# Row numbers of GpSimd's indirect transfers, read from the table instead of from one-column copies

**Profile.** How to read it: one execution, slowest core, us unless ns; L and a number is a source line. 1 busy time by engine, 2 the same in 40 slices (tenths; PEclk the granted TensorE clock), 3 DMA queues, 4 the chain that set the end, 5 groups by cost and what they waited for, 6 DMA issues and landing times.

```text
span 1277.2 us, 20420 instructions
## 1 busy us (share of the span) xinstructions
PE 1210.4 (95%) x7357; PEld 1089.5 (85%) x7358; DVE 504.4 (39%) x833; ACT 397.4 (31%) x765; POOL 153.2 (12%) x184
## 2 busy tenths in 40 slices
PE   4999559999999879999999999999999999999998
PEld 4898439989989859999999999988888899999997
DVE  5999763443444242232233233234334224223321
ACT  5667414554544331121122122123222112112111
POOL 3455522232232100000000000000000000000000
PEclk9999769999999879999999999999999999999999
DMA  8777222344244233011011011011001101300000
GB/s 302 258 249 256 74 78 87 135 142 142 86 164 169 75 130 99 26 50 50 1 50 49 0 49 49 0 50 51 1 1 50 50 1 50 123 0 0 25 25 25
DMA packets 50964, 102.86 MB, mean 81 GB/s; under 512 B 7184, under 2 KB 32784, under 8 KB 50784
## 3 DMA queue, kind: packets, MB, share of 16 engines
q1 hardware_dynamic: 42304, 84.28, 19.2%
q0 software_dynamic: 3520, 10.82, 2.7%
q10 hardware_dynamic: 5088, 7.08, 1.6%
HBM read 87.42 MB, written 14.75 MB: 80 GB/s over the span
## 4 chain that ended last, share of the span: by engine, by line
PE 91%; DVE 3%; DMA 2%; issue 1%; ACT 1%; SPq 1%; POOL 0%; ACTq 0%; DVEq 0%; POOLq 0%
PE bank L763 11%; PE bank L765 11%; PE bank L764 11%; PE bank L778 10%; PE bank L780 10%; PE bank L779 10%; PE bank L672 3%; PE bank L684 3%; PE bank L686 3%; PE bank L685 3%; PE bank L674 3%; PE bank L673 3%; PE bank L695 2%; PE bank L580 1%; PE bank L563 1%; PE bank L589 1%
## 5 line engine op out<-in xcount | busy, mean ns | idle before, releaser
L997 ACT ACTIVATE act_hi<-bank 128x512 fp32r<-128x512 f32 x192 | 114.9, 598 | 583.6 <-PE bank L765 583.6
L778 PE MATMUL bank<-w_hi,act_hi 128*128 128x384 f32 x768 | 258.5, 337 | 0.0
L780 PE MATMUL bank<-w_hi,act_lo 128*128 128x384 f32 x768 | 258.1, 336 | 0.0
L779 PE MATMUL bank<-w_lo,act_hi 128*128 128x384 f32 x768 | 258.1, 336 | 0.0
L763 PE MATMUL bank<-xt_hi,w_hi 128*128 128x512 f32 x576 | 228.2, 396 | 2.9 <-DVE xt_lo L1419 2.9
L764 PE MATMUL bank<-xt_lo,w_hi 128*128 128x512 f32 x576 | 227.8, 396 | 0.0
L765 PE MATMUL bank<-xt_hi,w_lo 128*128 128x512 f32 x576 | 227.8, 395 | 0.0
L1446 DVE SCALAR_TENSOR_TENSOR act_lo<-bank,act_hi 128x512 fp32r<-128x512 f32 x192 | 132.2, 689 | 163.8 <-ACT act_hi L997 163.8
L778 PEld LDWEIGHTS bank<-w_hi,act_hi 128*128 128x128 f32 x768 | 144.4, 188 | 1.1
L779 PEld LDWEIGHTS bank<-w_lo,act_hi 128*128 128x128 f32 x768 | 144.4, 188 | 0.9
L780 PEld LDWEIGHTS bank<-w_hi,act_lo 128*128 128x128 f32 x768 | 144.4, 188 | 0.0
(11 more groups left out here) (188 smaller groups left out, 1359.6 us busy)
## 6 DMA issues: line engine op xcount, KB each, us to landing
inputs<-qka SPq DMA_DIRECT2D x24, 512.0 KB, 4.0
w_raw<-w1a SPq DMA_DIRECT2D x8, 1536.0 KB, 6.9
w_raw<-w2a SPq DMA_DIRECT2D x8, 1536.0 KB, 6.5
w_raw<-w1b SPq DMA_DIRECT2D x8, 1536.0 KB, 6.4
w_raw<-w2b SPq DMA_DIRECT2D x8, 1536.0 KB, 6.6
inputs<-gated SPq DMA_DIRECT2D x24, 256.5 KB, 2.7
vin<-v SPq DMA_DIRECT2D x24, 256.0 KB, 4.2
x_rows<-x_sb ACTq DMA_DIRECT2D x24, 192.0 KB, 2.3
```

Source lines behind the costliest of these rows:

```text
L778: pe.matmul(o, act_hi[:, f, r], w2_hi[:, f, :], start=(f == 0), stop=False)
L779: pe.matmul(o, act_hi[:, f, r], w2_lo[:, f, :], start=False, stop=False)
L780: last = pe.matmul(o, act_lo[:, f, r], w2_hi[:, f, :], start=False, stop=(f == FT - 1))
L997: act.activation(act_hi[:, f, :], d_h[f % BANKS][:, :], ACT.Relu).then_inc(dh_hi, 1)
```

**Old kernel.**

| what | value |
|---|---|
| time, median of 3 runs | 1276.92 us (1276.18 to 1277.35) |
| profiled execution, its own time | 1278.89 us |
| its span | 1277.2 us |
| TensorE busy | 1210.4 us (95%) |
| VectorE busy | 504.4 us (39%) |
| ScalarE busy | 397.4 us (31%) |
| GpSimd busy | 153.2 us (12%), 184 instructions |
| chain that ended last | TensorE 91%, VectorE 3%, transfers 2%, GpSimd 0% |
| 0 to 175 us (attention, routing) | TensorE busy 130.16 us |
| 175 to 446 us (sparse tiles) | TensorE busy 266.07 us of 271, GpSimd 69.69 |
| 446 to 457 us (between the stages) | TensorE busy 2.21 us of 11 |
| 457 to 1277 us (dense stage) | TensorE busy 811.93 us of 820 |

**Task.**

```python
def _moe_ref(x, expert_emb, tau, w1, w2):            # N, D, E, F = 3072, 384, 8, 1024
    ...
    expert_idx = np.argmax(logits, axis=1)
    ...
    gate_w = probs[np.arange(N), expert_idx]
    for e in range(E):
        mask = expert_idx == e
        h = np.maximum(x[mask] @ w1[e], 0.0)
        out[mask] = gate_w[mask, None] * (h @ w2[e])

def reference(**kwargs):
    attn_out = _attn_ref(**attn_kwargs)
    x = np.ascontiguousarray(attn_out.transpose(0, 2, 1, 3)).reshape(B * S, H * D)
    x = _moe_ref(x=x, **moe_kwargs)
    return _moe2_ref(x=x, **moe2_kwargs)              # four experts, every token through each
```

**Change tried.** The three one-column tiles for row numbers and four semaphores go away. Each indirect transfer takes its 128 row numbers straight from a column of the table, where before GpSimd copied the column, waited for its own copy and incremented another semaphore. Columns are now chosen by a constant, so GpSimd's loops over pairs of tiles are written out. The waits for other engines and the order of the transfers are the same.

```diff
@@ -165,8 +165,6 @@
         slow_sum = sb(early, "slow_sum", [P, E1 + 1])
         bad_i = sb(early, "bad_i", [1, 1], I32)
         ones_f = sb(early, "ones_f", [P, P])
-        gather_idx = [sb(early, f"gather_idx{j}", [P, 1], I32) for j in range(2)]
-        scatter_idx = sb(early, "scatter_idx", [P, 1], I32)
         xg = [sb(early, f"xg{j}", [P, MODEL]) for j in range(2)]
         xg_hi = sb(early, "xg_hi", [P, MODEL], F32R)
         xg_lo = sb(early, "xg_lo", [P, MODEL], F32R)
@@ -258,10 +256,6 @@
         pick_ready = sem("pick_ready")
         slot_ready = sem("slot_ready")
         route_ready = sem("route_ready")
-        gather_set = sem("gather_set")
-        scatter_set = sem("scatter_set")
-        gather_go = sem("gather_go")
-        scatter_go = sem("scatter_go")
         gathered = [sem("gathered0"), sem("gathered1")]
         scattered = sem("scattered")
         tx_ready = sem("tx_ready")
@@ -499,22 +493,16 @@
             def gather(i, j, first=False):
                 if not first:
                     pool.wait_ge(tx_ready, i - 1)
-                pool.tensor_copy(gather_idx[j][:, :], gather_all[:, bass.ds(i, 1)]).then_inc(gather_set, 1)
-                pool.wait_ge(gather_set, i + 1)
-                pool.sem_inc(gather_go, 1)
                 pool.indirect_dma_start(out=xg[j][:, :], out_offset=None, in_=x_dram[:, :],
-                                        in_offset=bass.IndirectOffsetOnAxis(ap=gather_idx[j][:, 0:1], axis=0),
+                                        in_offset=bass.IndirectOffsetOnAxis(ap=gather_all[:, i:i + 1], axis=0),
                                         ).then_inc(gathered[j], 16)
 
             def scatter(i, first=False):
                 if not first:
                     pool.wait_ge(scattered, i * 16)
                 pool.wait_ge(down_copied, i + 1)
-                pool.tensor_copy(scatter_idx[:, :], scatter_all[:, bass.ds(i, 1)]).then_inc(scatter_set, 1)
-                pool.wait_ge(scatter_set, i + 1)
-                pool.sem_inc(scatter_go, 1)
                 pool.indirect_dma_start(out=y_dram[:, :],
-                                        out_offset=bass.IndirectOffsetOnAxis(ap=scatter_idx[:, 0:1], axis=0),
+                                        out_offset=bass.IndirectOffsetOnAxis(ap=scatter_all[:, i:i + 1], axis=0),
                                         in_=yg[:, :], in_offset=None).then_inc(scattered, 16)
 
             gather(0, 0, first=True)
@@ -523,14 +511,13 @@
             gather(3, 1)
             pool.wait_ge(route_ready, 2)
             scatter(0, first=True)
-            with pool.Fori(0, NT // 2 - 2) as pair:
-                for j in range(2):
-                    gather(pair * 2 + (j + 4), j)
-                    scatter(pair * 2 + (j + 1))
+            for i in range(1, NT - 3):
+                gather(i + 3, (i + 3) % 2)
+                scatter(i)
 
 
             def live(i):
-                return pool.value_load(live_i[0:1, bass.ds(i, 1)], min_val=0, max_val=1)
+                return pool.value_load(live_i[0:1, i:i + 1], min_val=0, max_val=1)
 
             def gather_if(i, j):
                 with pool.If(live(i - 1)):
@@ -540,10 +527,9 @@
                 with pool.If(live(i)):
                     scatter(i)
 
-            with pool.Fori(NT // 2 - 2, TILES // 2 - 2) as pair:
-                for j in range(2):
-                    gather_if(pair * 2 + (j + 4), j)
-                    scatter_if(pair * 2 + (j + 1))
+            for i in range(NT - 3, TILES - 4):
+                gather_if(i + 3, (i + 3) % 2)
+                scatter_if(i)
             gather_if(TILES - 1, 0)
             for i in range(TILES - 4, TILES):
                 scatter_if(i)
```

**Forecast.** TensorE, busy 266.07 of 271 us in the tile loop, was taken as the bound, with only the first gather and last scatter on the path: 1276.92 - 1.6 = 1275.3 us, 8 times in 10 between 1273.9 and 1277.2.

**After the run.** New time over old: 0.9952, so close to no change.

The change made the kernel faster by half a percent: 1271.47 us median of 7 runs (1270.44 to 1273.19) against 1277.35 us for the kernel before in the same comparison (1274.78 to 1279.99). The ratio is 0.9952, 95% interval [0.9938, 0.9965].

The account below looks back on a forecast made before the run.

Parts of the forecast that it names:

- all but two of the 55 indirect transfers are slack: In the tile loop others do not wait for GpSimd, so the 53 copies removed there are nearly all slack.
- the first gather and the last scatter give 1.6 us: These two transfers lie on the path to the end; each gives 0.5 to 1.1 us, together some 1.6 us.
- preparation that stays: Between copy and transfer, about half of the 0.98 and 0.80 us was put down to transfer preparation and GpSimd's increment.
- the change acts only where row numbers are handed to GpSimd's transfers: Only GpSimd's indirect transfers are affected; the dense stage, 820 us, is untouched and only begins earlier.
- longer code might arrive late and cost 1 to 3 us: Code fetched late at first gather or last scatter loses 1 to 3 us, 1278.5; over 0.2% slower: chance 0.09.

**Why the prediction was right in direction and wrong in size.**

The main cause of the measured 5.9 us (1277.35 to 1271.47) has two parts of about equal size. One was foreseen: two of GpSimd's indirect transfers stand on the path to the end. Putting the copies back into the changed kernel raised its ratio to the kernel before from 0.9952 to 0.9976, 3 us. The other was not foreseen: the tiles that the change removed moved the operands of TensorE's matmuls to other addresses. Moving only these addresses in the kernel before brought the ratio 0.9979, 2.7 us.

- **That all but two of the 55 indirect transfers are slack** was right. In the kernel after GpSimd waits 195.3 us for ScalarE's results, before 151.2, and TensorE is busy without a gap from 210 to 400 us in both. With the copies in the changed kernel and without them, the tiles follow each other at the same distance, 9.49 to 9.51 us.
- **That the first gather and the last scatter give 1.6 us** was right in mechanism and too small. TensorE waited 5.4 us for the first gather and 4.3 after; it waited 7.9 us for the rows of the dense stage and 6.6 after: 1.1 + 1.3 = 2.4 us. With the copies put back into the changed kernel both waits came back (5.3 and 8.0 us); that the loops were written out saved nothing. The sum had one term, how much earlier the two instructions start, with about half of the 0.98 and 0.80 us between copy and transfer taken as preparation that stays. That term was about right: the first gather's instruction started 1.04 us earlier, and from the end of ScalarE's copy to the scatter's instruction it was 1.19 us before (446.93 to 448.12) and 0.75 after (440.26 to 441.01), together 1.5 us. The step that failed here is that the length of the transfer itself was taken as unchanged, without a reason: the last scatter's instruction took 0.97 in place of 1.85 us, and the scatter landed after 2.57 in place of 3.47 us, 0.9 us for which the sum had nothing.
- **That the change acts only where row numbers are handed to GpSimd's transfers**, and the stretch between the two transfers stays as it was, is the step that failed most: the sum had no term for it. The three one-column tiles took 96 bytes, and without them the stationary operand of the matmuls with `w1` (`xg_hi`, `xg_lo`) begins at 0 in place of 32 modulo 64. These matmuls of 512 columns, 18 in each tile, then start 0.229 in place of 0.233 us apart. The pitch of a tile fell from 9.58 to 9.50 us, and the 27 tiles from 250.4 to 248.2 us between their first and last transposes of hidden rows. Moving only the addresses in the kernel before made it 1274.3 us, ratio 0.9979 [0.9969, 0.9990]. Putting only `xg_hi` and `xg_lo` back to 32 in the changed kernel made it 1274.8 us, ratio 0.9981 [0.9971, 0.9991], with a pitch of 9.57 us and 250.1 us for the tiles; the 0.3 us to 250.4 go with the hidden rows, whose tiles moved from 32 to 0 too.
- **That longer code might arrive late and cost 1 to 3 us** did not happen. The code of TensorE moved by 12 slots of 64 bytes. The kernel before with only this shift had the ratio 0.9994 [0.9982, 1.0006], and 244 slots more left the changed kernel at 1271.1 us. One branch of TensorE took 2.33 us in the trace of the kernel before and 0.34 us in the seven other traces, one of them with the same code in the same slots; it belongs to that execution and not to the change. In that trace the long branch added 0.8 us of idle time, and the last 24 matmuls of the sparse stage took 2.8 us longer than after. So its span (1277.2 us, 7.3 more than after) is not a measure of the change.
- **What stays open:** the clock for the last 24 matmuls of the sparse stage was at 1.2 GHz for some of the time in all three traces with `xg_hi` at 32 modulo 64, and in none of the five with it at 0, with the same idle time of 1.85 us ahead of them in all but the trace with the long branch. Where it fell with that idle time, the last scatter started about 1.6 us later (8.69 us behind the scatter before it in the kernel with `xg_hi` put back, against 7.12 in the kernel after). That may be why the measured ratios for the address (2.7 us, and 3 to 4 us) are larger than the 2.2 and 1.9 us of the tiles. Eight traces do not show whether the address brings it about. The clock also differs between runs of one kernel, and the time goes with it: of 52 runs of the kernel before, the 10 with a mean granted clock of 0.975 took 1278.8 us on average and the 10 with 0.981 took 1275.7.

**What to carry to other kernels.**

When a change removes or adds a small buffer, compare the addresses of the matmul operands behind it: with the stationary operand at 32 modulo 64 the 512-column matmuls were 0.233 in place of 0.229 us apart here, 1.9 us in all, as much as the whole saving that was predicted. Ask of an indirect transfer only where TensorE waits for it; there, let it read its indices where they were made, since a copy ahead of it cost 1.1 us at the first gather and 1.3 us at the last scatter. And before a long branch or a lowered clock in one trace is put down to a change, look for it in the trace of a second build with the same code.

**What the runs showed of the hardware that was not expected.**

- The distance of these full-clock matmuls of 512 columns depended on the start of the stationary operand: 0.229 us at 0 modulo 64, 0.233 us at 32, the only two starts that were tried. In the same traces those of the dense stage are 0.233 us apart in all eight kernels; there the stationary weights begin at 0 and the moving rows `xt_hi` at 32 modulo 64. Moving `xt_hi` was not tried. The matmuls of 384 columns with `w2` hardly changed: 0.173 us apart with `hid_hi` at 32 or at 0, and 0.03 us less for a tile at 0.
- A copy of the row numbers ahead of the last scatter also made the transfer's own instruction longer, 1.85 to 1.93 us in the five traces with copies and 0.97 us in the three without, with the same number of rows and the same destination. Why, no run shows.
- Of 55 indirect transfers, the same seven gathers had longer instructions than the rest in every trace: 1.75 us with copies, about 1.45 us without, against about 1.0. Why these seven, no run shows.
